# Recurrent attention and two projections on one core: regrouped chunks, GpSimd's order, and waits per bank

**Profile.** How to read it: one execution, slowest core, us unless ns; L and a number is a source line. 1 busy time by engine, 2 the same in 40 slices (tenths; PEclk the granted TensorE clock), 3 DMA queues, 4 the chain that set the end, 5 groups by cost and what they waited for, 6 DMA issues and landing times.

```text
span 468.5 us, 7437 instructions
## 1 busy us (share of the span) xinstructions
PE 447.0 (95%) x2947; PEld 389.9 (83%) x2947; DVE 204.0 (44%) x359; ACT 173.0 (37%) x351; POOL 106.9 (23%) x89
## 2 busy tenths in 40 slices
PE   7887979899999999999999899899999999999997
PEld 3776878787887788788889899799989998999896
DVE  6542655545543633663224322533344334343433
ACT  3366472362352235422223222433333333333332
POOL 2569583140130002101930287000000000000000
PEclk9987999999999999999999899999999999999999
DMA  8979490710540200003200243000001000010001
GB/s 191 283 254 414 97 258 1 248 24 1 181 92 1 87 28 1 0 1 118 101 1 1 62 126 92 0 1 0 2 1 57 0 1 0 1 57 0 1 1 56
DMA packets 11127, 33.30 MB, mean 71 GB/s; under 512 B 1365, under 2 KB 3589, under 8 KB 9877
## 3 DMA queue, kind: packets, MB, share of 16 engines
q1 hardware_dynamic: 11092, 32.83, 23.1%
HBM read 30.74 MB, written 2.05 MB: 70 GB/s over the span
## 4 chain that ended last, share of the span: by engine, by line
PE 90%; DVE 3%; issue 2%; DMA 2%; ACT 1%; SPq 0%; DVEq 0%; ACTq 0%
PE banks L1022 47%; PE banks L1059 18%; PE banks L1044 14%; PE banks L894 3%; PE banks L929 3%; PE banks L924 2%; DMA tok_buf<-tok 2%; PE banks L908 1%; PE banks L972 1%; PE banks L939 1%; PE banks L949 1%; DVE head_of_row L723 0%; ACT weights L522 0%; ACT x_parts L545 0%; DVE banks L808 0%
## 5 line engine op out<-in xcount | busy, mean ns | idle before, releaser
L1022 PE MATMUL banks<-x_parts,w_slots 128*128 128x512 f32 (+1 forms) x984 | 202.0, 357 | 3.3 <-DVE x_parts L715 3.3
L1022 PEld LDWEIGHTS banks<-x_parts,w_slots 128*128 128x128 f32 x984 | 163.3, 196 | 27.0 <-DVE x_parts L715 3.8
L583 ACT ACTIVATE a_copy<-banks 128x512 f32<-128x512 f32 (+1 forms) x96 | 52.2, 544 | 141.3 <-PE banks L1022 141.2
L590 ACT ACTIVATE hidden_high<-banks 128x512 fp32r<-128x512 f32 (+1 forms) x96 | 52.3, 545 | 108.8 <-DVE banks L808 72.1
L817 DVE TENSOR_TENSOR hidden_low<-banks,hidden_high 128x512 fp32r<-128x512 f32 (+1 forms) x96 | 60.0, 625 | 58.7 <-ACT hidden_high L590 54.0
L808 DVE TENSOR_TENSOR banks<-banks,a_copy 128x256 f32<-128x256 f32 (+1 forms) x48 | 27.2, 566 | 108.0 <-PE banks L1022 98.6
L1044 PE MATMUL banks<-hidden_high,w_slots 128*128 128x256 f32 (+1 forms) x240 | 66.1, 349 | 2.1 <-issue 2.1
L810 DVE SCALAR_TENSOR_TENSOR banks<-banks,a_copy 128x512 f32<-128x512 f32 x48 | 33.6, 700 | 71.4 <-ACT a_copy L583 71.4
L1044 PEld LDWEIGHTS banks<-hidden_high,w_slots 128*128 128x128 f32 x240 | 41.4, 192 | 8.2 <-issue 3.2
L1044 PE MATMUL banks<-hidden_low,w_slots 128*128 128x256 f32 (+1 forms) x144 | 47.9, 339 | 0.0
L1059 PE MATMUL banks<-w_slots,hidden_high 128*128 128x320 f32 x216 | 47.8, 308 | 0.0
(11 more groups left out here) (111 smaller groups left out, 360.4 us busy)
## 6 DMA issues: line engine op xcount, KB each, us to landing
w_raw<-w SPq DMA_DIRECT2D x12, 576.0 KB, 9.5
weights<-a_scratch SPq DMA_DIRECT2D x5, 1024.0 KB, 7.3
qk_buf<-qk SPq DMA_DIRECT2D x12, 384.0 KB, 7.4
w_raw<-w SPq DMA_DIRECT2D x9, 352.0 KB, 2.9
w_raw_extra<-w SPq DMA_DIRECT2D x7, 352.0 KB, 5.7
tok_buf<-tok SPq DMA_DIRECT2D x6, 336.0 KB, 5.0
o_gate<-og SPq DMA_DIRECT2D x6, 320.0 KB, 4.4
tok_buf<-tok SPq DMA_DIRECT2D x6, 320.0 KB, 4.2
```

Source lines behind the costliest of these rows:

```text
L583: act.activation(acp[:, 0:t.size], banks[:, t.bank if t.layer else 0, 0:t.size], ACT.Identity).then_inc(copy_done, 1)
L590: act.activation(hh[:, t.n % 3, 0:t.size], banks[:, t.bank, 0:t.size], ACT.Identity).then_inc(high_done, 1)
L1022: ins = nc.tensor.matmul(banks[:, bank, 0:t.size], w, xs[:, xi, t.cols], start=(n == 0), stop=(n == len(terms) - 1))
```

**Old kernel.**

- time, median of 3 runs: 469.96 us (469.4 to 470.14)
- profiled execution: its time, its span: 470.2 us, 468.5 us
- TensorE busy, share of the span: 447.0 us, 95%
- VectorE, ScalarE, GpSimd busy: 204.0, 173.0, 106.9 us
- L478, GpSimd's low part of a weight tile, x12: 30.1 us, mean 2512 ns
- granted TensorE clock, 20 to 30 us / 40 to 50 us / 100 to 110 us: 0.83 / 0.66 / 1.00

**Task.**

```python
for t in range(S):                       # per batch and head
    m_new = np.maximum(f[t] + m, i[t])
    C = exp(f[t] + m - m_new) * C + exp(i[t] - m_new) * outer(v[t], k[t])
    n = exp(f[t] + m - m_new) * n + exp(i[t] - m_new) * k[t]
    y[t] = sigmoid(o[t]) * (C @ q[t]) / np.maximum(abs(n @ q[t]), 1.0)
    m = m_new
x = y as (1536 tokens, 320)
x = ((x @ w_a) * (x @ w_b)) @ w_out      # inner width 1536
h = x @ w_in                             # inner width 2048
out = np.maximum(0.01 * h, h) @ w_out2   # (1536, 320)
```

**Modification.** q and k of a chunk come in one transfer over all 128 partitions, with the gaps between the batches' rows padded in DRAM (chunk 0 in two transfers by heads), so the clears of the gaps go. The groups of the first layer are chunks 0, 1, 2+3 and 4+5, where they were 0, 1+2, 3+4 and 5. The attention of later chunks starts at other places. GpSimd does its work in another fixed order. The sums of chunk 0's gates are spread by 16 narrow products where they were 4 wide ones over a built block tile. At a change of group each output bank waits for the reader of that bank alone. TensorE does 10 dummy products where it did 8, and 5 more behind the transposes of chunk 0.

```diff
-SPANS1 = ((0, 1), (1, 2), (3, 2), (5, 1))
+SPANS1 = ((0, 1), (1, 1), (2, 2), (4, 2))
-START = {1: 6, 2: 15, 3: 26, 4: 36, 5: 50}
+START = {1: 13, 2: 24, 3: 35, 4: 50, 5: 60}
...
-            self.bank = 4 if self.chunks == 1 and self.j % 2 and (self.g == 0 or self.j > LAG + 2) else 1
+            self.bank = 4 if self.chunks == 1 and self.j % 2 else 1
...
+        def free_bank(t, kc):
+            bank = kc if t.chunks == 2 else kc // 2
+            return {0: 1, 1: 2, 2: 4}[bank] if SPANS1[t.g - 1][1] == 2 else {0: 1, 1: 2, 2: 0}[bank]
...
             def load_qk(c):
-                for b in reversed(range(B)):
-                    if c == 0 and b == 0:
-                        sp.wait_ge(gaps_cleared, 1)
-                    sp.dma_start(qk[half(b, PADDED), c % 2], qk_d[c, b]).then_inc(qk_in[c % 2], 16)
+                sp.dma_start(qk[:, c % 2], qk_d[c]).then_inc(qk_in[c % 2], 16)
+
+            def load_qk0(j):
+                heads = slice(HU * j, HU * (j + 1))
+                sp.dma_start(qk[:, 0, :, heads], qk_d[0, :, :, heads]).then_inc(qk0_in[j], 16)
...
-            sp.wait_ge(gaps_cleared, 2)
             load_qk(1)
             load_w1(4)
+            load_w1(5)
...
+            load_w1(6)
             load_a(1)
-            load_w1(5)
+            load_w1(7)
             sp.wait_ge(e_out, 16)
-            sp.wait_ge(gaps_cleared, 3)
+            sp.wait_ge(gaps_cleared, 1)
             load_e(1)
             load_o(1)
-            load_w1(6)
-            load_w1(7)
             load_tok(1)
...
-            pool.wait_ge(consts, CONSTS)
-            pool.wait_ge(gaps_cleared, 1)
-            nc.gpsimd.memset(qk[32:HALF, 1, 1], 0.0).then_inc(gaps_cleared, 1)
-            pool.wait_ge(gaps_cleared, 2)
-            nc.gpsimd.memset(qdec[32:HALF], 0.0).then_inc(gaps_cleared, 1)
-            pool.wait_ge(gaps_cleared, 3)
...
+            pool.wait_ge(pre0, 6)
+            nc.gpsimd.memset(qdec[32:HALF], 0.0).then_inc(gaps_cleared, 1)
+            pool.wait_ge(gaps_cleared, 1)
...
             w1_low(2)
             k_decayed(0)
-            w1_low(3)
-            for place in range(2 * TILES1):
-                c, n = ahead(place)
-                if c:
-                    if n == -2 and c < NCH - 1:
-                        state_decayed(c)
-                    if n <= 0:
-                        mask(c, n + 3)
-                    if n == -1 and c < NCH - 1:
-                        k_decayed(c)
-                    if n == 0:
-                        q_decayed(c)
-                if place % 2 and place // 2 + 4 < NT1:
-                    w1_low(place // 2 + 4)
+            for j in range(3, 9):
+                w1_low(j)
+            for c in START:
+                if c < NCH - 1:
+                    k_decayed(c)
+                mask(c, 0)
+                if c < NCH - 1:
+                    state_decayed(c)
+                mask(c, 1)
+                mask(c, 2)
+                mask(c, 3)
+                q_decayed(c)
+                if c == 1:
+                    for j in range(9, NT1):
+                        w1_low(j)
...
-            nc.vector.memset(qk[32:HALF, 0, 1], 0.0).then_inc(gaps_cleared, 1)
...
+            nc.vector.tensor_copy(ident_r[:], ident[:]).then_inc(consts_r, 1)
+            nc.vector.tensor_copy(later_r[:], later_steps[:]).then_inc(consts_r, 1)
             for n in range(4):
                 rows = slice(QUAD * n, QUAD * (n + 1))
                 first = QUAD * n + quarter(n).start
-                ins = nc.vector.tensor_copy(head_of[rows], ident[rows, first:first + HU])
-            ins.then_inc(consts_r, 1)
-            nc.vector.tensor_copy(ident_r[:], ident[:]).then_inc(consts_r, 1)
-            nc.vector.tensor_copy(later_r[:], later_steps[:]).then_inc(consts_r, 1)
+                nc.vector.tensor_copy(head_of[rows], ident[rows, first:first + HU]).then_inc(consts_r, 1)
...
-            nc.vector.tensor_tensor(a_blocks[:].rearrange("p (h t) -> p h t", t=L),
-                                    a_cum0[:].unsqueeze(1).to_broadcast([P, HU, L]),
-                                    head_of[:].unsqueeze(2).to_broadcast([P, HU, L]), ALU.mult).then_inc(pre0, 1)
...
-            for part in range(2):
...
+            for x in range(HU):
+                for n in range(4):
+                    rows = slice(QUAD * n, QUAD * n + BH)
+                    h = QUAD * n + quarter(n).start + x
+                    nc.tensor.matmul(banks[:, quarter(n).start // HU, x * L:(x + 1) * L],
+                                     ident[rows, h:h + 1].to_broadcast([BH, P]), a_cum0[rows], start=False, stop=False)
...
             transpose_y(0, 1)
-            keep_warm(8, ident, ident)
+            keep_warm(10, ident, ident)
             transpose_x0(0)
+            keep_warm(5, ident, ident)
...
-                    if bank == 4 and t.g:
-                        pe.wait_ge(xs1_ready, x1_parts(t.g))
...
-                    if t.j == 0 and t.g:
-                        pe.wait_ge(xs1_ready, x1_parts(t.g))
-                        pe.wait_ge(low_done, t.n)
                     for kc in range(KC):
+                        if t.j == 0 and t.g:
+                            pieces = free_bank(t, kc)
+                            if pieces:
+                                pe.wait_ge(xs1_ready, x1_parts(t.g - 1) + pieces)
...
                             pe.wait_ge(out_copied[i // 2], 2 * (t.g - 1) + i % 2 + 1)
-                        else:
+                        elif OUT[i] == OT + 2:
                             pe.wait_ge(xs1_ready, x1_parts(len(SPANS1)))
                             pe.wait_ge(low_done, TILES1)
```

More of the change, by code:

```diff
@@ L54 @@
 EXTRA = 7
-PADDED = 48
 MASKED = -2.0 ** 99
-START = {1: 6, 2: 15, 3: 26, 4: 36, 5: 50}
+START = {1: 13, 2: 24, 3: 35, 4: 50, 5: 60}
 STEP_AT = (0, 1, 2, 3, 4, 5, 6, 8)
@@ L141, in build @@
         ea = below("ea", L)
-        a_blocks = below("a_blocks", HU * L)
         later_steps = below("later_steps", L)
@@ L188, in build @@
         gates0_in = sem("gates0_in")
+        qk0_in = [sem(f"qk0_in{j}") for j in range(2)]
         gates_in = sem("gates_in")
@@ L378, in _ @@
             sp.dma_start(ogate[:], o_d[:, 0]).then_inc(o_in, 16)
-            load_qk(0)
+            load_qk0(0)
+            load_qk0(1)
             load_v(0)
@@ L464, in q_decayed @@
             def q_decayed(c):
-                pool.wait_ge(qk_in[c % 2], 32 * (c // 2 + 1))
+                pool.wait_ge(qk_in[c % 2], 16 * ((c + 1) // 2))
                 pool.wait_ge(eab_in, 32 * c)
@@ L738, in _ @@
             nc.vector.tensor_tensor_scan(a_cum0[:], ones[:], a_dec0[:], 0.0, ALU.mult, ALU.add).then_inc(pre0, 1)
-            dve.wait_ge(pre0, 4)
-            dve.wait_ge(consts_r, 1)
-            nc.vector.tensor_tensor(a_blocks[:].rearrange("p (h t) -> p h t", t=L),
-                                    a_cum0[:].unsqueeze(1).to_broadcast([P, HU, L]),
-                                    head_of[:].unsqueeze(2).to_broadcast([P, HU, L]), ALU.mult).then_inc(pre0, 1)
             nc.vector.tensor_tensor(i0, i0, m_run[:, 0:L], ALU.subtract).then_inc(pre0, 1)
-            dve.wait_ge(pre0, 6)
+            dve.wait_ge(pre0, 5)
             nc.vector.tensor_tensor(w_row0[:], i0, a_cum0[:], ALU.subtract).then_inc(pre0, 1)
@@ L751, in _ @@
                                          ALU.max).then_inc(pre, 1)
-            dve.wait_ge(pre0, 7)
+            dve.wait_ge(pre0, 6)
             nc.vector.tensor_tensor(wst0[:], w_row0[:], a_cum0[:, L - 1:L].to_broadcast([P, L]),
@@ L885, in scores @@
                 if j == 0:
-                    pe.wait_ge(qk_in[c % 2], 32 * (c // 2 + 1))
                     if c:
+                        pe.wait_ge(qk_in[c % 2], 16 * ((c + 1) // 2))
                         pe.wait_ge(xs_ready, 2 * c)
+                    else:
+                        pe.wait_ge(qk0_in[0], 16)
                 elif c:
                     pe.wait_ge(p_ready, 4 * c + 2)
+                else:
+                    pe.wait_ge(qk0_in[1], 16)
                 for x in range(HU):
@@ L960, in _ @@
             keep_warm(3, ones, ones)
-            pe.wait_ge(consts_r, 3)
+            pe.wait_ge(consts_r, 2)
             for n in range(4):
@@ L966, in _ @@
                                  later_r[:].unsqueeze(1).to_broadcast([P, HU, L]), start=True, stop=False)
-            for part in range(2):
-                pe.wait_ge(pre0, 7 if part else 5)
+            pe.wait_ge(pre0, 4)
+            for x in range(HU):
                 for n in range(4):
                     rows = slice(QUAD * n, QUAD * n + BH)
[L971 to L978, removed]
+                    h = QUAD * n + quarter(n).start + x
+                    nc.tensor.matmul(banks[:, quarter(n).start // HU, x * L:(x + 1) * L],
+                                     ident[rows, h:h + 1].to_broadcast([BH, P]), a_cum0[rows], start=False, stop=False)
+            pe.wait_ge(pre0, 6)
+            pe.wait_ge(consts_r, 6)
+            for n in range(4):
```

(11 more changed lines are left out.)

**Effect.** The edit saved 3.5% of the run time.

The changed kernel took 452.88 us (median of 4 runs, 452.2 to 455.25) against 469.7 us (469.4 to 470.14): a ratio of 0.965 with a 95% interval of 0.9613 to 0.9687. The profiled execution took 453.33 us, with a span of 451.6 us.

What follows compares the result with a forecast made beforehand. TensorE, busy for 95% of the span, was taken to set the time, with gains only in its waits and low clock. 10 us of waits, 6 of clock and 2 of start sum to 18: 470 to 452 us, range 447 to 460.

Steps and rivals of the forecast that it cites:

- The step on chunk 1: First layer: attention of chunk 1 moves from place 6 to 13, after its k, v and gate rows can have come.
- The rival, a lag of GpSimd's splits in the first twelve tiles: Group 0: lagging splits or weight transfers bring the lower clock, costing 24 us against 18, about 476 us; slower 0.06.
- The waits, forecast at 10 us: TensorE's waits for state updates, x parts, chunk 2's scores and banks: up to 12 us removable, 10 counted.
- The wait before the first tile: TensorE waits for x parts, 3.3 us together with the wait before group 1; dummies fill the one before the first tile.
- the wait at the change of layer: Where the second layer first writes its banks: 1.9 us of waiting, to be freed by the per-bank waits.
- The clock, forecast at 6 us: Tiles behind long waits: 1.6 us for each, about 6 us from four places with smaller ones, partly by dummies.
- four places behind long waits: Tiles run at the low clock there, 1.6 us each; with the smaller places around them about 6 us.
- After each long wait the granted clock is low: TensorE's products behind waits: the first tile's 16 take 3.59 us, those at 58 us 1.95; 1.6 us per such tile.
- The start, forecast at 2 us: Before the first scores: GpSimd's clears and the block product go, about 2 us earlier if q and k land in time.

**Why the prediction was right, and where its terms were off.**

The forecast was 452 us, 18 us less than before (10 for waits, 6 for the low clock, 2 for an earlier start), and the time was 452.88 us against 469.7. Its account was that TensorE sets the time and loses it in waits and in the low clock behind them, and that the change removes both. That is what the measured times and the traces show: the span fell by 16.9 us, of which 2.2 us lie before the first tile, 7.8 us are time in which TensorE stood still in the first layer (264.30 - 253.89 = 10.4 us before, 247.81 - 245.24 = 2.6 us after), and about 6.9 us are the same products taking less time (253.89 - 245.24 = 8.65 us, less the 1.7 us of work that the new grouping moves into the second layer's stretch). That the sum came so near is in part luck: the waits brought less than forecast and the clock more.

**The main cause.** Regrouping the chunks, with later starting places, and GpSimd's new order belong together. The two alone, put into the kernel before, gave 461.7 us against 470.4; the regrouping alone gave only 466.5 us against 469.9; and with GpSimd's old order the changed kernel took 458.5 us instead of 452.9. In the kernel before the attention of chunks 1 and 2 both ran within the first twelve tiles, and waited there 3.1 us for a state update and 2.4 us for scores. The new grouping with its starting places takes chunk 2 out of these tiles and moves chunk 1 to a later place in them. The new order has GpSimd multiply k by its decay weights before TensorE comes for it: at 43.43 us, where with the old order it was 49.26 us (0.8 us of that is a later start of that execution). The rest of the change without these two (waits per bank, earlier start, dummies, transfers) gave 463.2 us against 470.4. So the parts are 8.7 and 7.2 us, and the whole is 16.8 us. Of the four low places of the clock in the kernel before, the two alone left the one at the first tile and brought one at the change of layer (0.69 from 285 to 290 us); without the two only the one behind the scores of chunk 2 was left (0.69 from 65 to 70 us). The new order without the new groups, and the transfers without the rest, were not run.

**The step on chunk 1.** I wrote that its attention moves to a place after its k, v and gate rows can have come. That names one supplier of two. In the kernel before, the chain of waits and GpSimd's timeline show both (start, us):

```profile
32.99 8.07 DMA tok_buf<-tok
```

```profile
41.53 1.27 POOL L461 TENSOR_TENSOR tok_buf<-tok_buf,per_step 128x640 f32<-128x640 f32 x1
```

Of the wait of 3.14 us, up to 42.90 us, 1.3 us lie before the transfer landed (41.06 us) and 1.8 us behind it, where GpSimd finished a mask and then multiplied k by its decay weights. With groups and places moved alone the update still waited 1.86 us for that step, which ended at 52.57 us, and a low clock followed. The data had come by then: with the same transfers and GpSimd's new order the step began at 46.33 us. The engine that prepares it was busy with masks and a split. The forecast had GpSimd only as a risk, through its splits, and put no gain down to its order.

**The rival, a lag of GpSimd's splits in the first twelve tiles,** did not come: the six splits ran in one piece from 28.43 to 43.47 us, and the changed kernel has no wait of TensorE for one. Where TensorE waited for ScalarE's copy it was 0.3 us.

**The waits, forecast at 10 us,** brought 7.8. Two steps were off. The wait before the first tile went from 1.64 to 0.53 us because dummies fill it (without the added ones it was 1.6 us, and the tile began at 22.35 us instead of 22.20); that is not time gained. And the wait at the change of layer, which I counted as freed, stayed: 1.9 us before, 2.0 after. The last group now has two chunks, and the chain of ScalarE and VectorE that drains it, that is, reads its output out of the banks, is longer. The end of that chain in the changed kernel (start, us):

```profile
280.63 0.39 ACT x_rest L604
...
281.04 0.43 DVE x_rest L824
...
281.49 0.42 ACT x_parts L607
...
281.94 0.43 DVE x_parts L827
...
282.41 0.70 PE banks L1062 x3
```

The rest of each chunk goes through four short operations on two engines in turn, one chunk after the other, and the product at 282.41 us waits for the last. With a wait per bank and one chunk in the last group (the old groups in the changed kernel) the same wait was 0.5 us; with two chunks, and every bank waiting for the whole group, it was 3.4 us. So the waits per bank did work; the new grouping used up what they gave at this place.

**The clock, forecast at 6 us,** was about 6.9. The forecast took four places behind long waits, with 1.6 us lost at each tile there. The rows show these four places directly: the granted clock was 0.58 (24 to 28 us), 0.50 (44 to 48 us), 0.63 (68 to 72 us) and 0.57 (260 to 264 us) before, and it is 1.00 in all of them after. An estimate from windows of 2 us, TensorE's busy time in the first layer times the missing share of the clock, gives 7.8 us before and nothing after, which is of the same size. The step "After each long wait the granted clock is low" was too strong: in the kernel before, the waits of 1.64 us up to 91.54 us and of 1.86 us up to 297.96 us were followed by a granted clock of 1.00 over 4 us. When every bank of the changed kernel waited for the whole group before again, 2.7 us more of standing still came with 3.0 us of slower products, and the kernel took 458.1 us. The Trainium skill states under "TensorE: Matmul & The Clock Gate", section "What's actually happening": "the default state is throttled, and activity releases the throttle". The trace agrees in that the low clock came behind waits; the release took its time, since from 44 to 48 us in the kernel before TensorE was busy throughout at 0.50, which is the level of 1.2 GHz.

**The start, forecast at 2 us,** was 2.2: the first tile began at 22.20 us instead of 24.38. In the kernel before two of VectorE's four copies took 0.90 and 0.99 us (from 2.44 and 3.35 us), and each ended 0.03 us behind one of GpSimd's clears:

```profile
2.36 0.95 POOL L446 MEMSET qk_buf<- 32x1024 f32 x1 [0.45 <-DVE qk_buf L653]
3.37 0.94 POOL L448 MEMSET q_decayed<- 32x1024 f32 x1
```

With the first of these clears gone and the second moved to 5.38 us the four copies took 0.73 us instead of 2.25. VectorE's own clear, 0.91 us, is gone too, and its first scan of the gates began at 3.28 us instead of 4.83; with the block product, 0.69 us, that makes the 2.2 us. The Trainium skill, "SBUF — State Buffer", section "SBUF: two separate sides", says that GpSimd and VectorE, the latter in a two-port mode or with two inputs in SBUF, hold a shared port pair as an exclusive lock, and that the other one is blocked for the whole instruction. The copies that ended with the clears fit that, but no run here moved the clears alone, and no row shows the mode of the copies. How much the added dummies gain is open as well: without them the kernel took 454.1 us, within the spread of the changed kernel's runs, while the trace shows the first tile's 16 products at 3.42 us instead of 2.17.

**What to carry to other kernels.**

Price a wait of TensorE twice: by its length, and by the products behind it, which may run at the lower clock; here the two cost about the same in all (7.8 and 6.9 us), though not at every wait. When work is moved to where its data has come, look for the engine that prepares that data too, and put its list in the order in which the work falls due; regrouping and moving the places alone gave a fifth of what the whole change gave (3.4 of 16.8 us). A regrouping also changes what has to drain at its last boundary, so read that boundary from the new group's size.

**What I had not expected of the hardware.**

The length of a wait alone did not tell whether the clock fell. In the kernel before, a wait of 1.64 us ahead of the first tile was followed by a granted clock of 0.58 (24 to 28 us), and another of 1.64 us at 91.54 us by one of 1.00. In the changed kernel the wait of 2.02 us at the change of layer cost no clock; with GpSimd's old order put back, the same wait of 2.02 us was followed by 0.66 from 290 to 295 us. At the change to a group of two chunks, a wait of 2.14 us was followed by 0.57 over 4 us when the changed kernel waited for whole groups, and one of 2.13 us by 1.00 with only the new groups and GpSimd's order in the kernel before. The low clock need not follow at once: with the new groups and places alone the update behind the 1.86 us wait began at 52.67 us and took 0.82 us, as at the full clock, and the products from 56.88 us on took 3.71 us for 16.
